# A fused attention and projection kernel: the projection's first weights split on other engines, and another order inside a head

## The chip, the cores and the metric

The kernel runs on one core of a Trainium2 chip. The metric is the device time of one execution in microseconds (us), the median of three runs.

## The reference

Attention over 32 (batch, head) pairs with queries averaged in pairs, then a projection, a softmax-weighted activation, a layer norm and a second projection:

```python
q_pool = q.reshape(B, H, S // 2, 2, D).mean(axis=3)          # B, H, S, D = 4, 8, 1152, 64
scores = np.matmul(q_pool, k.transpose(0, 1, 3, 2)) / np.sqrt(D)
scores = scores - np.max(scores, axis=-1, keepdims=True)
attn = np.exp(scores)
attn = attn / (np.sum(attn, axis=-1, keepdims=True) + 1e-09)
x = np.matmul(attn, v)                                       # heads joined: 2304 rows x 512
h = x @ w_in                                                 # w_in: 512 x 1024
e = np.exp(h - np.max(h, axis=-1, keepdims=True))
solu = h * e / (np.sum(e, axis=-1, keepdims=True) + 1e-9)
mu, var = np.mean(solu, axis=-1, keepdims=True), np.var(solu, axis=-1, keepdims=True)
out = ((solu - mu) / np.sqrt(var + 1e-6) * g_ln) @ w_out     # w_out: 1024 x 512
```

## The kernel before

The 32 heads are passed through a software pipeline: in each turn every engine works on parts of up to five heads, in an order of its own that is written out in its function `step(n)`; semaphores join the engines. For one head TensorE computes 14 score tiles for the row maxima (`score_for_max`, reduced by VectorE), nine score tiles in two halves each (`score`), and 15 parts of the product with the values (`weigh_values`). ScalarE takes the exponential of each of the nine tiles twice, rounded to 16 bits and in full; VectorE subtracts the two for five tiles, GpSimd for four (`low_part`), and the two score buffers are given back by that. ScalarE also places the transposed keys and queries, GpSimd splits k, q and v into high and low parts. The projection that follows multiplies high and low parts of x and of the weights; `split_w` on VectorE makes both parts of w_in (four tiles of 128x1024) in turn 30, while head 31 is scored, and `begin_projections` puts the first tiles of the projection into the last turns. Head h's first exponentials wait for its scores; w_out is loaded when the scores of head 30 are done. The turns 4 to 27 are a hardware loop with four turns in its body; the last turns are written out.

Of the kernel before, what the change touches and what calls it, by code (L numbers as in the profile page):

```python
# [33 lines left out]
def build(nc, q, k, v, w_in, w_out, g_ln, out):  # L34
# [35 lines left out]
    FH = DFF // 2  # L70

# [11 lines left out]
    with keep:  # L83
# [341 lines left out]
        def _(pool):  # L425
# [98 lines left out]

            def begin_projections(n, part):

                if part == 0 and last_head(n):
                    pool.wait_ge(k_turned, NCH * HEADS)
                    pool.wait_ge(q_turned, NCH * HEADS // 2)
                    pool.wait_ge(x_stored, H)  # L530
                    fetch(tile(0))
                if part == 1 and last_head(n):
                    fetch(tile(1))
                if part == 2 and last_head(n, 1):
                    take_rstd(tile(0))

            def step(n):

                low_part(n - 1, 2)
                low_part(n - 1, 3)  # L540
                split_v(n)
                split_k(n + 3)
                low_part(n, 0)
                if n.j % 2 == 0:
                    split_q(n + 4)
                begin_projections(n + 1, 0)
                low_part(n, 1)
                begin_projections(n + 1, 1)
                begin_projections(n, 2)

# [13 lines left out]
        def _(act):  # L564
# [88 lines left out]

            def high_of_w_out(c):
# [8 lines left out]
            def begin_projections(n, part):  # L663
# [5 lines left out]
                if part == 2 and last_head(n):  # L669
                    place_x(tile(1))  # L670
                if part in (10, 11, 12, 13) and last_head(n):
                    high_of_w_out(part - 10)

            def step(n):

                exp_full(n + 1, 0)
                begin_projections(n, 0)
                begin_projections(n, 10)
                if n.j % 2 == 1:
                    place_q(n + 3, 1)  # L680
                exp_high(n + 1, 1)
                exp_full(n + 1, 1)
                if n.j % 2 == 1:
                    place_q(n + 3, 2)
                exp_high(n + 1, 2)
                exp_full(n + 1, 2)
                exp_high(n + 1, 3)
                exp_full(n + 1, 3)
                exp_high(n + 1, 4)
                exp_full(n + 1, 4)  # L690
                place_k(n + 3, 0)
                exp_high(n + 1, 5)
                exp_full(n + 1, 5)
                place_k(n + 3, 1)
                exp_high(n + 1, 6)
                exp_full(n + 1, 6)
                move_first_maxima(n + 2)
                exp_high(n + 1, 7)
                begin_projections(n, 11)
                begin_projections(n, 2)  # L700
                exp_full(n + 1, 7)
                place_k(n + 3, 2)
                exp_high(n + 1, 8)
                begin_projections(n, 1)
                begin_projections(n, 12)
                exp_full(n + 1, 8)
                if n.j % 2 == 0:
                    place_q(n + 4, 0)
                exp_high(n + 2, 0)
                begin_projections(n, 13)  # L710
# [34 lines left out]
        def _(dve):  # L745
# [147 lines left out]
            def split_w(t):  # L893

                if t == 0:
                    dve.wait_ge(w_loaded, 16 * KD)
                    dve.wait_ge(q_turned, NCH * HEADS // 2)
                raw = w_in_raw[:, t, :]
                nc.vector.tensor_copy(wi_high[:, t, :], raw).then_inc(w_high_done, 1)
                dve.wait_ge(w_high_done, t + 1)  # L900
                nc.vector.tensor_tensor(wi_low[:, t, :], raw, wi_high[:, t, :].bitcast(fp32),
                                        ALU.subtract).then_inc(wi_ready, 1)

# [7 lines left out]
            def begin_projections(n, part):  # L911

                if part in (6, 7, 8, 9) and last_head(n, -1):
                    split_w(part - 6)
# [11 lines left out]
            def step(n):  # L926

                begin_projections(n, 6)
                low_part(n + 1, 0)
                reduce_scores(n + 2, 7)  # L930
                reduce_scores(n + 2, 8)
                begin_projections(n, 2)
                begin_projections(n, 7)
                row_vmax(n + 2)
                begin_projections(n, 10)
                reduce_scores(n + 2, 9)
                reduce_scores(n + 2, 10)
                low_part(n + 1, 2)
                begin_projections(n, 8)
                reduce_scores(n + 2, 11)  # L940
                reduce_scores(n + 2, 12)
                begin_projections(n, 11)
                low_part(n + 1, 4)
                begin_projections(n, 9)
                reduce_scores(n + 2, 13)
                finish_max(n + 2)
                reduce_scores(n + 3, 0)
                begin_projections(n, 3)
                begin_projections(n, 4)
                reduce_scores(n + 3, 1)  # L950
                begin_projections(n, 12)
                reduce_scores(n + 3, 2)
                low_part(n + 1, 6)
                reduce_scores(n + 3, 3)
                reduce_scores(n + 3, 4)
                begin_projections(n, 13)
                scale_of_v(n + 2)
                begin_projections(n, 14)
                begin_projections(n, 15)
                reduce_scores(n + 3, 5)  # L960
                begin_projections(n, 16)
                low_part(n + 1, 8)
                begin_projections(n, 17)
                normalize(n)
                begin_projections(n + 1, 5)
                reduce_scores(n + 3, 6)
# [40 lines left out]
        def _(pe):  # L1007
# [173 lines left out]
            def step(n):  # L1181

                begin_projections(n - 1, 1)
                score(n, 4)
                score(n, 5)
                begin_projections(n - 1, 2)
                begin_projections(n - 1, 3)
                score_for_max(n + 1, 9)
                score(n, 6)
                score(n, 7)  # L1190
                score_for_max(n + 1, 10)
                turn_k(n + 2, 0)
                weigh_values(n - 1, 3)
                weigh_values(n - 1, 4)
                score(n, 8)
                score(n, 9)
                score_for_max(n + 1, 11)
                score_for_max(n + 1, 12)
                weigh_values(n - 1, 5)
                weigh_values(n - 1, 6)  # L1200
                weigh_values(n - 1, 7)
                score(n, 10)
                score(n, 11)
                score_for_max(n + 1, 13)
                turn_k(n + 2, 1)
                weigh_values(n - 1, 8)
                weigh_values(n - 1, 9)
                score(n, 12)
                score_for_max(n + 2, 0)
                score(n, 13)  # L1210
                weigh_values(n - 1, 10)
                score_for_max(n + 2, 1)
                score(n, 14)
                score(n, 15)
                score_for_max(n + 2, 2)
                begin_projections(n + 1, 0)
                turn_k(n + 2, 2)
                score_for_max(n + 2, 3)
                score(n, 16)
                score(n, 17)  # L1220
                weigh_values(n - 1, 11)
                weigh_values(n - 1, 12)
                score_for_max(n + 2, 4)
                weigh_values(n - 1, 13)
                weigh_values(n - 1, 14)
                bound_v(n + 1)
                score_for_max(n + 2, 5)
                if n.j % 2 == 1:
                    turn_q(n + 3, 0)
# [4 lines left out]
                score_for_max(n + 2, 7)  # L1234
                begin_projections(n, 4)
                score(n + 1, 3)
                if n.j % 2 == 1:
                    turn_q(n + 3, 1)
                weigh_values(n, 0)
                weigh_values(n, 1)  # L1240
                weigh_values(n, 2)
                score_for_max(n + 2, 8)
# [58 lines left out]
```

## Time and profile before

| | before |
|---|---|
| median of 3 runs | 718.93 us (717.83 to 722.02) |
| the profiled execution | 719.07 us, span 717.3 us |
| TensorE busy (PE) | 670.3 us, 93% |
| VectorE busy (DVE) | 570.9 us, 80% |
| ScalarE busy (ACT) | 463.2 us, 65% |
| GpSimd busy (POOL) | 408.6 us, 57% |
| TensorE in the chain that ended last | 64% |
| VectorE in the chain that ended last | 18% |

The span is that of one profiled execution. Attention fills it up to about 477 us, the projection the rest. A busy share over the whole span mixes the two stages, so the stages are read one by one.

### The profile page before, as it was taken

To read this page: it belongs to the slowest core of one execution; us is meant where nothing else is said; L and a number is where in the kernel's file an instruction comes from. 1 tells how busy PE (TensorE), PEld (TensorE's weight loads), DVE (VectorE), ACT (ScalarE), POOL (GpSimd) and SP (SyncE) were. 2 spreads that over 40 slices of the span, in tenths; PEclk is the share of its full clock that TensorE was granted. 3 is DMA by queue.
4 is the path that set the end of the run, shared out by engine and by line. 5 is a ranking of instruction groups with operands and counts; after the bars stand their busy time and mean duration, and the time that the engine had idled before them with its cause. 6 is when DMAs were issued, how large, how long until landed. Compare 5 with 4: busy or idle time off the path is not lost.

```text
span 717.3 us, 20757 instructions
## 1 busy us (share of the span) xinstructions
PE 670.3 (93%) x7176; PEld 589.5 (82%) x7176; DVE 570.9 (80%) x1152; ACT 463.2 (65%) x842; POOL 408.6 (57%) x375
## 2 busy tenths in 40 slices
PE   4789999999999999999999999888999999999996
PEld 3588888889889889898898898776888888888884
DVE  8779998999999999999999989867656565667552
ACT  2578988789889889898898898753222222223321
POOL 5489898797898898988988975621100101010000
PEclk9999999999999999999999999979999999999999
DMA  5655665566466566657666743411010101010011
GB/s 178 169 128 124 154 154 119 126 146 153 117 143 155 134 129 153 148 116 156 167 163 170 162 93 72 127 39 31 16 31 15 29 15 29 15 29 16 18 27 29
DMA packets 92100, 71.61 MB, mean 100 GB/s; under 512 B 67872, under 2 KB 67872, under 8 KB 92064
## 3 DMA queue, kind: packets, MB, share of 16 engines
q1 hardware_dynamic: 91840, 71.12, 43.2%
q8 instruction: 23, 0.38, 0.2%
q14 instruction: 13, 0.11, 0.0%
q10 hardware_dynamic: 224, 0.00, 0.0%
HBM read 32.51 MB, written 4.72 MB: 52 GB/s over the span
## 4 chain that ended last, share of the span: by engine, by line
PE 64%; DVE 18%; issue 7%; ACT 3%; DMA 3%; SPq 3%; DVEq 1%; POOL 0%; POOLq 0%; ACTq 0%
PE h_ps L1153 13%; PE y_ps L1280 12%; PE st_ps L1093 9%; PE smax_ps L1070 7%; PE st_ps L1094 7%; DVE chunk_max L787 6%; DVE p_low L817 4%; PE pv_ps L1118 4%; PE pv_ps L1123 3%; PE pv_ps L1119 3%; DVE p_low L813 3%; SPq L344 3%; DMA qT<-neg_max 2%; PE zt_ps L1260 2%; PE tr_ps L1024 2%
## 5 line engine op out<-in xcount | busy, mean ns | idle before, releaser
L787 DVE TENSOR_REDUCE chunk_max<-smax_ps 128x1 f32<-128x384 f32 (+1 forms) x442 | 228.8, 536 | 25.1 <-PE smax_ps L1070 23.0
L606 ACT ACTIVATE p_high<-st_ps 128x576 f16<-128x576 f32 x288 | 187.9, 653 | 55.4 <-PE st_ps L1094 52.5
L502 POOL TENSOR_TENSOR p_low<-p_pool,p_high 128x576 f16<-128x576 f32 x128 | 177.2, 1397 | 50.4 <-ACT p_pool L626 50.4
L1118 PE MATMUL pv_ps<-v_parts,p_high 128*128 128x65 f16 x1440 | 150.9, 195 | 3.4 <-DVE x_all L853 2.3
L1119 PE MATMUL pv_ps<-v_parts,p_high 128*128 128x64 f16 x1440 | 148.9, 193 | 0.0
L1118 PEld LDWEIGHTS pv_ps<-v_parts,p_high 128*128 128x128 f16 x1440 | 124.6, 99 | 17.9 <-issue 3.9
L523 POOL TENSOR_TENSOR rstd<-spread,neg_half 128x1 f32<-128x1 f32 x18 | 9.9, 551 | 209.8 <-DVE spread L879 209.8
L1119 PEld LDWEIGHTS pv_ps<-v_parts,p_high 128*128 128x128 f16 x1440 | 127.4, 98 | 0.0
L1123 PE MATMUL pv_ps<-v_parts,p_low 128*128 128x65 f16 x1152 | 126.2, 195 | 0.0
L1123 PEld LDWEIGHTS pv_ps<-v_parts,p_low 128*128 128x128 f16 x1152 | 107.9, 98 | 0.0
L1093 PE MATMUL st_ps<-qT,odd_kT 128*128 128x288 f32 x288 | 89.9, 325 | 11.2 <-DVE p_low L817 6.6
L1093 PE MATMUL st_ps<-qT,even_kT 128*128 128x288 f32 x288 | 90.2, 325 | 6.2 <-DMA qT<-neg_max 2.6
L626 ACT ACTIVATE p_pool<-st_ps 128x576 f32<-128x576 f32 x128 | 84.1, 657 | 2.8 <-POOL p_low L502 2.7
L1094 PE MATMUL st_ps<-qT,even_kT 128*128 128x288 f32 x288 | 82.0, 296 | 0.0
L1094 PE MATMUL st_ps<-qT,odd_kT 128*128 128x288 f32 x288 | 81.9, 297 | 0.0
L817 DVE TENSOR_TENSOR p_low<-st_ps,p_high 128x576 f16<-128x576 f32 x96 | 72.0, 750 | 8.5 <-ACT st_ps L614 7.4
L1070 PE MATMUL smax_ps<-odd_kT,qT_max 128*128 128x384 f32 x192 | 74.0, 387 | 0.4 <-DVE chunk_max L787 0.3
L1070 PE MATMUL smax_ps<-even_kT,qT_max 128*128 128x384 f32 x186 | 71.4, 388 | 1.4 <-DVE chunk_max L787 1.3
L1093 PEld LDWEIGHTS st_ps<-qT,odd_kT 128*128 128x128 f32 x288 | 54.9, 191 | 18.2 <-DVE p_low L817 10.5
L813 DVE TENSOR_TENSOR p_low<-p_dve,p_high 128x576 f16<-128x576 f32 x64 | 64.4, 1007 | 1.4 <-ACT p_dve L626 1.4
L1093 PEld LDWEIGHTS st_ps<-qT,even_kT 128*128 128x128 f32 x288 | 54.7, 190 | 13.0 <-DVE p_low L817 6.1
L614 ACT ACTIVATE st_ps<-st_ps 128x576 f32<-128x576 f32 x96 | 62.7, 653 | 0.0
(106 smaller groups left out, 1567.3 us busy)
## 6 DMA issues: line engine op xcount, KB each, us to landing
k_raw<-in_k SPq DMA_DIRECT2D x32, 288.0 KB, 3.5
q_raw<-in_q SPq DMA_DIRECT2D x16, 576.0 KB, 4.2
v_raw<-in_v SPq DMA_DIRECT2D x32, 288.0 KB, 2.9
qT<-qT SPq DMA_DIRECT2D x16, 288.0 KB, 3.8
even_kT<-even_kT SPq DMA_DIRECT2D x16, 288.0 KB, 3.2
k_pair<-even_kT SPq DMA_DIRECT2D x32, 144.0 KB, 3.7
odd_kT<-odd_kT SPq DMA_DIRECT2D x16, 288.0 KB, 3.3
k_pair<-odd_kT SPq DMA_DIRECT2D x32, 144.0 KB, 3.5
```

The source lines that it names most:

```text
L502: nc.gpsimd.tensor_tensor(low_of(r, t), p_pool[:, s, :], high_of(r, t), ALU.subtract).then_inc(pool_low, 1)
L606: nc.scalar.activation(high_of(r, t).rearrange("p (g c) -> p g c", g=2), scores_of(n, t), ACT.Exp, scale=SM_SCALE)
L787: nc.vector.reduce_max(chunk_max[:, m.j % 2, j, c:c + 1], maxima_bank(m, o)[:, 0:wide], AX.X).then_inc(smax_reduced, 1)
L817: nc.vector.tensor_tensor(low, scores_of(n, t), high, ALU.subtract).then_inc(dve_low, 1)
L1070: nc.tensor.matmul(maxima_bank(m, o)[:, 0:CW if j < FULL else KH // 2], qT_max[:, m.j % UH, j * P:(j + 1) * P], keys, start=True, stop=Tru ...
L1093: nc.tensor.matmul(bank, kT_both[r][:, keys], qT_both[:, s, queries], start=True, stop=False)
L1094: last = nc.tensor.matmul(bank, kT_one[r][:, keys], qT_one[:, s, queries], start=False, stop=True)
L1118: nc.tensor.matmul(sums, high, v_parts[:, r, t, D:VW], start=(t == 0), stop=False)
L1119: last = nc.tensor.matmul(sums[:, 0:D], high, v_parts[:, r, t, 0:D], start=False, stop=(t == KT - 1 and j == FULL))
L1123: last = nc.tensor.matmul(sums, low, v_parts[:, r, t, D:VW], start=False, stop=(t == KT - 1))
L1153: last = nc.tensor.matmul(h_ps[x.j % 2][:, cols], a[:, part], w[:, t, cols], start=(t == 0 and e == 0), stop=(t == KD - 1 and e == 2))
L1280: last = nc.tensor.matmul(y_ps[:, :], a[:, part], w[:, t, :], start=(t == 0 and e == 0), stop=(t == KF - 1 and e == 2))
```

## The change

VectorE's `split_w` is gone. ScalarE now makes the high parts of w_in, one tile in each of turns 28 and 29 and two in turn 30 (`W_IN_HIGH`), and GpSimd the low parts, two in turn 29 and two in turn 30 (`W_IN_LOW`). All engines' orders inside a turn are rewritten: ScalarE's, VectorE's and GpSimd's turns begin at another point of the cycle, GpSimd splits q after its second low part instead of before it, ScalarE places q's middle third ahead of the next head's first exponential, VectorE does `normalize` and the last low part ahead of two more maxima, and TensorE's matmuls of a turn are interleaved anew. `high_of_w_out` begins while head 31's exponentials run instead of after them, and so does `place_x` of the first tile.

```diff
--- before.py
+++ after.py
@@ -68,6 +68,7 @@
     TILES = B * SQ // P
     WHOLE = B * FULL
     FH = DFF // 2
+    W_IN_HIGH, W_IN_LOW = (-3, -2, -1, -1), (-2, -2, -1, -1)
 
 
     POOL_LO = [1, 3, 5, 7]
@@ -522,6 +523,12 @@
                 pool.wait_ge(spread_done, x.count(lambda t: t + 1))
                 nc.gpsimd.tensor_tensor(rstd[:, :], spread[:, :], neg_half[:, :], ALU.pow).then_inc(rstd_done, 1)
 
+            def low_of_w_in(t):
+
+                pool.wait_ge(w_high_done, t + 1)
+                nc.gpsimd.tensor_tensor(wi_low[:, t, :], w_in_raw[:, t, :], wi_high[:, t, :].bitcast(fp32),
+                                        ALU.subtract).then_inc(wi_ready, 1)
+
             def begin_projections(n, part):
 
                 if part == 0 and last_head(n):
@@ -529,6 +536,8 @@
                     pool.wait_ge(q_turned, NCH * HEADS // 2)
                     pool.wait_ge(x_stored, H)
                     fetch(tile(0))
+                if part in (6, 7, 8, 9) and last_head(n, W_IN_LOW[part - 6]):
+                    low_of_w_in(part - 6)
                 if part == 1 and last_head(n):
                     fetch(tile(1))
                 if part == 2 and last_head(n, 1):
@@ -536,17 +545,21 @@
 
             def step(n):
 
-                low_part(n - 1, 2)
-                low_part(n - 1, 3)
-                split_v(n)
-                split_k(n + 3)
-                low_part(n, 0)
+                begin_projections(n + 1, 0)
+                low_part(n, 1)
                 if n.j % 2 == 0:
                     split_q(n + 4)
-                begin_projections(n + 1, 0)
-                low_part(n, 1)
+                begin_projections(n, 6)
                 begin_projections(n + 1, 1)
+                low_part(n, 2)
+                begin_projections(n, 8)
+                begin_projections(n, 7)
+                low_part(n, 3)
+                split_v(n + 1)
+                split_k(n + 4)
+                low_part(n + 1, 0)
                 begin_projections(n, 2)
+                begin_projections(n, 9)
 
             attention(pool, step)
 
@@ -651,6 +664,13 @@
                 nc.scalar.activation(e_sb[:, :], h_ps[x.j % 2][:, :], ACT.Exp, bias=h_negmax[:, :],
                                      accum_out=e_sum[:, :]).then_inc(h_exped, 1)
 
+            def high_of_w_in(t):
+
+                if t == 0:
+                    act.wait_ge(w_loaded, 16 * KD)
+                    act.wait_ge(q_turned, NCH * HEADS // 2)
+                nc.scalar.activation(wi_high[:, t, :], w_in_raw[:, t, :], ACT.Copy).then_inc(w_high_done, 1)
+
             def high_of_w_out(c):
 
                 if c == 0:
@@ -668,46 +688,52 @@
                     exp_h(tile(0))
                 if part == 2 and last_head(n):
                     place_x(tile(1))
+                if part in (6, 7, 8, 9) and last_head(n, W_IN_HIGH[part - 6]):
+                    high_of_w_in(part - 6)
                 if part in (10, 11, 12, 13) and last_head(n):
                     high_of_w_out(part - 10)
 
             def step(n):
 
-                exp_full(n + 1, 0)
+                if n.j % 2 == 0:
+                    place_q(n + 2, 2)
                 begin_projections(n, 0)
+                begin_projections(n, 6)
+                exp_high(n, 2)
+                exp_full(n, 2)
+                exp_high(n, 3)
+                exp_full(n, 3)
+                exp_high(n, 4)
+                begin_projections(n, 7)
+                exp_full(n, 4)
                 begin_projections(n, 10)
+                begin_projections(n, 8)
+                place_k(n + 2, 0)
+                exp_high(n, 5)
+                exp_full(n, 5)
+                place_k(n + 2, 1)
+                exp_high(n, 6)
+                exp_full(n, 6)
+                move_first_maxima(n + 1)
+                exp_high(n, 7)
+                exp_full(n, 7)
+                place_k(n + 2, 2)
+                exp_high(n, 8)
+                exp_full(n, 8)
+                begin_projections(n, 11)
+                begin_projections(n, 2)
+                begin_projections(n, 1)
+                if n.j % 2 == 1:
+                    place_q(n + 3, 0)
+                begin_projections(n, 9)
                 if n.j % 2 == 1:
                     place_q(n + 3, 1)
+                begin_projections(n, 12)
+                exp_high(n + 1, 0)
+                begin_projections(n, 13)
+                exp_full(n + 1, 0)
                 exp_high(n + 1, 1)
                 exp_full(n + 1, 1)
-                if n.j % 2 == 1:
-                    place_q(n + 3, 2)
-                exp_high(n + 1, 2)
-                exp_full(n + 1, 2)
-                exp_high(n + 1, 3)
-                exp_full(n + 1, 3)
-                exp_high(n + 1, 4)
-                exp_full(n + 1, 4)
-                place_k(n + 3, 0)
-                exp_high(n + 1, 5)
-                exp_full(n + 1, 5)
-                place_k(n + 3, 1)
-                exp_high(n + 1, 6)
-                exp_full(n + 1, 6)
-                move_first_maxima(n + 2)
-                exp_high(n + 1, 7)
-                begin_projections(n, 11)
-                begin_projections(n, 2)
-                exp_full(n + 1, 7)
-                place_k(n + 3, 2)
-                exp_high(n + 1, 8)
-                begin_projections(n, 1)
-                begin_projections(n, 12)
-                exp_full(n + 1, 8)
-                if n.j % 2 == 0:
-                    place_q(n + 4, 0)
-                exp_high(n + 2, 0)
-                begin_projections(n, 13)
 
             attention(act, step)
 
@@ -890,17 +916,6 @@
                 nc.vector.tensor_tensor(xT_low[:, :], xt_ps[:, :], xT_high[:, :].bitcast(fp32),
                                         ALU.subtract).then_inc(x_low_done, 1)
 
-            def split_w(t):
-
-                if t == 0:
-                    dve.wait_ge(w_loaded, 16 * KD)
-                    dve.wait_ge(q_turned, NCH * HEADS // 2)
-                raw = w_in_raw[:, t, :]
-                nc.vector.tensor_copy(wi_high[:, t, :], raw).then_inc(w_high_done, 1)
-                dve.wait_ge(w_high_done, t + 1)
-                nc.vector.tensor_tensor(wi_low[:, t, :], raw, wi_high[:, t, :].bitcast(fp32),
-                                        ALU.subtract).then_inc(wi_ready, 1)
-
             def low_of_w_out(t):
 
                 dve.wait_ge(wo_high_done, t + 1)
@@ -910,8 +925,6 @@
 
             def begin_projections(n, part):
 
-                if part in (6, 7, 8, 9) and last_head(n, -1):
-                    split_w(part - 6)
                 if part in range(10, 10 + KF) and last_head(n):
                     low_of_w_out(part - 10)
                 if part == 2 and last_head(n):
@@ -925,45 +938,41 @@
 
             def step(n):
 
-                begin_projections(n, 6)
-                low_part(n + 1, 0)
-                reduce_scores(n + 2, 7)
-                reduce_scores(n + 2, 8)
+                reduce_scores(n + 3, 0)
                 begin_projections(n, 2)
-                begin_projections(n, 7)
-                row_vmax(n + 2)
                 begin_projections(n, 10)
-                reduce_scores(n + 2, 9)
-                reduce_scores(n + 2, 10)
-                low_part(n + 1, 2)
-                begin_projections(n, 8)
-                reduce_scores(n + 2, 11)
-                reduce_scores(n + 2, 12)
+                reduce_scores(n + 3, 1)
                 begin_projections(n, 11)
-                low_part(n + 1, 4)
-                begin_projections(n, 9)
-                reduce_scores(n + 2, 13)
-                finish_max(n + 2)
-                reduce_scores(n + 3, 0)
                 begin_projections(n, 3)
                 begin_projections(n, 4)
-                reduce_scores(n + 3, 1)
                 begin_projections(n, 12)
+                low_part(n + 1, 6)
                 reduce_scores(n + 3, 2)
-                low_part(n + 1, 6)
                 reduce_scores(n + 3, 3)
-                reduce_scores(n + 3, 4)
                 begin_projections(n, 13)
                 scale_of_v(n + 2)
                 begin_projections(n, 14)
+                reduce_scores(n + 3, 4)
+                low_part(n + 1, 8)
+                normalize(n)
                 begin_projections(n, 15)
+                begin_projections(n, 16)
                 reduce_scores(n + 3, 5)
-                begin_projections(n, 16)
-                low_part(n + 1, 8)
+                reduce_scores(n + 3, 6)
+                low_part(n + 2, 0)
+                reduce_scores(n + 3, 7)
+                reduce_scores(n + 3, 8)
+                row_vmax(n + 3)
+                reduce_scores(n + 3, 9)
+                reduce_scores(n + 3, 10)
+                low_part(n + 2, 2)
+                reduce_scores(n + 3, 11)
+                reduce_scores(n + 3, 12)
                 begin_projections(n, 17)
-                normalize(n)
+                low_part(n + 2, 4)
+                reduce_scores(n + 3, 13)
+                finish_max(n + 3)
                 begin_projections(n + 1, 5)
-                reduce_scores(n + 3, 6)
 
             attention(dve, step)
 
@@ -1181,68 +1190,68 @@
             def step(n):
 
                 begin_projections(n - 1, 1)
-                score(n, 4)
-                score(n, 5)
+                score(n, 6)
+                score_for_max(n + 1, 9)
+                score(n, 7)
+                score_for_max(n + 1, 10)
                 begin_projections(n - 1, 2)
                 begin_projections(n - 1, 3)
-                score_for_max(n + 1, 9)
-                score(n, 6)
-                score(n, 7)
-                score_for_max(n + 1, 10)
-                turn_k(n + 2, 0)
-                weigh_values(n - 1, 3)
                 weigh_values(n - 1, 4)
+                weigh_values(n - 1, 5)
                 score(n, 8)
                 score(n, 9)
                 score_for_max(n + 1, 11)
+                turn_k(n + 2, 0)
+                weigh_values(n - 1, 6)
                 score_for_max(n + 1, 12)
-                weigh_values(n - 1, 5)
-                weigh_values(n - 1, 6)
-                weigh_values(n - 1, 7)
                 score(n, 10)
                 score(n, 11)
+                weigh_values(n - 1, 7)
+                weigh_values(n - 1, 8)
                 score_for_max(n + 1, 13)
                 turn_k(n + 2, 1)
-                weigh_values(n - 1, 8)
-                weigh_values(n - 1, 9)
+                score_for_max(n + 2, 0)
                 score(n, 12)
-                score_for_max(n + 2, 0)
                 score(n, 13)
-                weigh_values(n - 1, 10)
                 score_for_max(n + 2, 1)
                 score(n, 14)
                 score(n, 15)
+                turn_k(n + 2, 2)
+                weigh_values(n - 1, 9)
+                weigh_values(n - 1, 10)
+                begin_projections(n + 1, 0)
                 score_for_max(n + 2, 2)
-                begin_projections(n + 1, 0)
-                turn_k(n + 2, 2)
-                score_for_max(n + 2, 3)
                 score(n, 16)
                 score(n, 17)
+                score_for_max(n + 2, 3)
                 weigh_values(n - 1, 11)
                 weigh_values(n - 1, 12)
-                score_for_max(n + 2, 4)
                 weigh_values(n - 1, 13)
                 weigh_values(n - 1, 14)
                 bound_v(n + 1)
+                if n.j % 2 == 1:
+                    turn_q(n + 3, 0)
+                score_for_max(n + 2, 4)
                 score_for_max(n + 2, 5)
                 if n.j % 2 == 1:
-                    turn_q(n + 3, 0)
+                    turn_q(n + 3, 1)
                 score_for_max(n + 2, 6)
                 score(n + 1, 0)
                 score(n + 1, 1)
                 score(n + 1, 2)
-                score_for_max(n + 2, 7)
                 begin_projections(n, 4)
                 score(n + 1, 3)
                 if n.j % 2 == 1:
-                    turn_q(n + 3, 1)
+                    turn_q(n + 3, 2)
                 weigh_values(n, 0)
                 weigh_values(n, 1)
+                begin_projections(n, 5)
                 weigh_values(n, 2)
+                score_for_max(n + 2, 7)
+                weigh_values(n, 3)
                 score_for_max(n + 2, 8)
-                begin_projections(n, 5)
-                if n.j % 2 == 1:
-                    turn_q(n + 3, 2)
+                score(n + 1, 4)
+                score(n + 1, 5)
 
             attention(pe, step)
```

## Rows read from the trace of the kernel before

**Rows 1.** Windows: stretch, length, busy us (instructions) of PE, PEld, DVE, ACT, POOL; clock, DMA share, GB/s.
```profile
320.00:440.00 120.00, 116.37 (x1649) 106.20 (x1648) 110.88 (x245) 105.42 (x195) 102.14 (x89) 1.00 0.64 146
460.00:470.00 10.00, 7.49 (x96) 7.00 (x97) 9.86 (x13) 5.77 (x10) 5.74 (x5) 0.83 0.71 226
```

**Rows 2.** Timeline of turn 30 and after: start, us, engine, line, operation [idle before].
```profile
461.10 0.69 DVE L899 CAST wi_high<-w_in_raw 128x1024 fp32r<-128x1024 f32 x1
461.82 2.14 DVE L901 TENSOR_TENSOR wi_low<-w_in_raw,wi_high 128x1024 fp32r<-128x1024 f32 x1
463.88 0.74 DVE L817 TENSOR_TENSOR p_low<-st_ps,p_high 128x576 f16<-128x576 f32 x1
...
464.68 0.40 PE L1093 MATMUL st_ps<-qT,odd_kT 128*128 128x288 f32 x1 [2.21 <-DVE p_low L817]
...
474.61 0.69 ACT L614 ACTIVATE st_ps<-st_ps 128x576 f32<-128x576 f32 x1
```

**Rows 3.** Windows of PE alone: stretch, length, busy us (instructions), granted clock, DMA share, GB/s.
```profile
466.00:467.00 1.00, 1.00 (x20) 0.50 1.07 389
```

## The prediction

> Inside attention TensorE is the limit: between 320 and 440 us it is busy 116.4 of 120 us at the full clock [rows 1]. Only the missing 3.6 us can be won there by another order, some 11 us over the whole attention at that rate. At its end the limit is another one. VectorE splits w_in between the low parts of head 31; it is busy 9.86 of 10 us from 460 on, TensorE only 7.49 at a granted clock of 0.83 [rows 1]. One such split, 0.69 and 2.14 us, stands ahead of the low part that gives back a score buffer, and TensorE waits 2.21 us for it [rows 2]; afterwards its clock is granted at 0.50, the lower level [rows 3].
>
> The change takes about 11 us of splits off VectorE in that head. What is left binds it elsewhere: ScalarE's 18 exponentials, which start every 0.54 us, need 9.8 us, and with x placed and the first w_out tiles some 11.7 us, an estimate. Head 31 took from 460.3 to 475.3 us, 15.0 us, the last exponential ending there [rows 2]. So up to 3.3 us go. The exit stays: last exponential, low part, normalize, first product with head 31's values, and probably another dip of the clock there.
>
> The moved work costs little. ScalarE's four high parts, about 4 us, lie in turns in which it has a tenth or more of its time free, and GpSimd's low parts, about 9 us, come after its splits of k and q have ended. The new order keeps the matmuls the same. I count 2 us won over the 28 regular heads: normalize ahead of more maxima frees the accumulator sooner, but the two transposes of q close together can wait for ScalarE on every other head. Sum: 718.9 - 3.3 - 2 = 713.6 us.
>
> The strongest way to the other side: the new order makes TensorE wait 0.3 us more in every head for a score or maxima buffer, 9 us in all, against 3 won at the end, and the kernel takes 725 us.
>
> I predict 713.6 us, range 706 to 721; chances 0.55 faster, 0.30 within 0.5%, 0.15 slower.

## The result and the profile after

The runs of the kernel before are those made beside the changed one.

| | before | changed |
|---|---|---|
| median | 719.58 us (717.83 to 722.02, 4 runs) | 729.09 us (726.89 to 730.33, 4 runs) |
| ratio to the kernel before | 1 | 1.0118 (95% interval 1.0090 to 1.0146) |
| span of the profiled execution | 717.3 us | 726.5 us |
| TensorE in the chain that ended last | 64% | 46% |
| VectorE in that chain | 18% | 20% |
| "issue" in that chain | 7% | 14% |

"Issue" is time in which an engine of the chain waited for nothing that the profile shows. The ratio is the recorded one, with its interval; the quotient of the two medians alone would be 1.0132.

The kernel became slower. The head of the changed kernel's page shows how little the sums over the span say: every engine is busy about as long as before, VectorE 8 us longer (579.3 us against 570.9).

```profile
PE 671.6 (92%) x7176; PEld 587.1 (81%) x7176; DVE 579.3 (80%) x1144; ACT 459.8 (63%) x846; POOL 413.0 (57%) x379
```

The windows that answer to [rows 1], of the changed kernel, with the same columns:

```profile
320.00:440.00 120.00, 113.99 (x1597) 103.59 (x1596) 112.12 (x234) 101.48 (x191) 99.70 (x86) 1.00 0.62 143
...
460.00:470.00 10.00, 9.37 (x116) 8.27 (x115) 7.85 (x16) 8.14 (x15) 5.40 (x7) 0.85 0.25 44
...
480.00:490.00 10.00, 6.56 (x118) 5.72 (x118) 5.37 (x10) 7.28 (x13) 5.67 (x4) 1.00 0.26 53
490.00:500.00 10.00, 10.00 (x125) 8.64 (x124) 5.18 (x10) 4.25 (x7) 0.00 (x0) 1.00 0.01 2
```

In the regular stretch TensorE is less busy than before and gets fewer matmuls done in 120 us, while VectorE is busier: 112.12 us against 110.88.

**Where the time went.** One instruction ends each head: the write of `x_all` in `normalize`. Its starts, taken as marks from VectorE's timeline of both traces, divide the span:

| stretch (from one x_all write to another) | before | changed | difference |
|---|---|---|---|
| head 8 to 24, sixteen regular heads | 220.97 | 229.62 | +8.65 |
| head 24 to 27, and all up to head 8 | 42.00 and 171.69 | 42.85 and 171.58 | +0.74 |
| head 27 to 29 | 26.03 | 30.32 | +4.29 |
| head 29 to 31 | 31.96 | 24.66 | -7.30 |
| head 31 to the end | 224.65 | 227.47 | +2.82 |
| whole span | 717.3 | 726.5 | +9.2 |

A regular head takes 220.97 / 16 = 13.81 us before and 229.62 / 16 = 14.35 us after, 0.54 us more. That is the body of the loss. The last heads do bring something, 7.30 us, and give back 4.29 us ahead of it and 2.82 us behind it.

**What is longer in a regular head.** The groups of VectorE in those sixteen heads; the columns are count, busy us, mean ns of one, idle time before. Of the kernel before:

```profile
L787 DVE TENSOR_REDUCE chunk_max<-smax_ps 128x1 f32<-128x384 f32 (+1 forms) x224 | 116.2, 537 | 10.6 <-PE smax_ps L1070 10.1
...
L813 DVE TENSOR_TENSOR p_low<-p_dve,p_high 128x576 f16<-128x576 f32 x32 | 32.4, 1014 | 0.0
...
L795 DVE COPY chunk_max<-chunk_max 64x2 f32<-64x2 f32 x16 | 5.4, 340 | 0.5
```

Of the changed kernel:

```profile
L813 DVE TENSOR_REDUCE chunk_max<-smax_ps 128x1 f32<-128x384 f32 (+1 forms) x224 | 112.7, 535 | 4.8 <-PE smax_ps L1079 1.9 <-issue 1.4
L839 DVE TENSOR_TENSOR p_low<-p_dve,p_high 128x576 f16<-128x576 f32 x32 | 39.7, 1239 | 1.4 <-ACT p_dve L639 1.2
...
L821 DVE COPY chunk_max<-chunk_max 64x2 f32<-64x2 f32 x16 | 10.1, 632 | 0.6
```

The counts are equal, and two groups take longer for each instruction: the low parts whose two inputs lie both in SBUF (1.014 to 1.239 us, 7.3 us in sixteen heads), and a copy of 64x2 numbers in `finish_max` (0.340 to 0.632 us, 4.7 us). VectorE's busy time in these heads grows from 205.39 to 216.31 us, 0.68 us a head. The idle time ahead of the maxima halves: VectorE now waits less for TensorE, and TensorE more for it. TensorE's waits for VectorE's maxima between 171 and 400 us (us in total, times, longest; PEld is the loading of weights), of the kernel before:

```profile
PEld smax_ps L1070 <- DVE chunk_max L787: 1.9, 8, 0.2
```

Of the changed kernel:

```profile
PEld smax_ps L1079 <- DVE chunk_max L813: 9.9, 28, 0.6
...
PE smax_ps L1079 <- DVE chunk_max L813: 3.6, 12, 0.3
```

Why a copy of two numbers a partition takes almost a microsecond is seen when VectorE's and GpSimd's timelines are laid side by side. VectorE of the changed kernel, a head without a split of q:

```profile
304.75 1.87 DVE L839 TENSOR_TENSOR p_low<-p_dve,p_high 128x576 f16<-128x576 f32 x1
...
308.52 0.95 DVE L821 COPY chunk_max<-chunk_max 64x2 f32<-64x2 f32 x1
309.59 0.17 DVE L826 TENSOR_REDUCE neg_max<-chunk_max 128x5 f32<-128x20 f32 x1
...
310.63 0.75 DVE L839 TENSOR_TENSOR p_low<-p_dve,p_high 128x576 f16<-128x576 f32 x1
```

GpSimd of the changed kernel in the same stretch:

```profile
304.72 3.04 POOL L503 TENSOR_TENSOR p_low<-p_pool,p_high 128x576 f16<-128x576 f32 x2
308.14 1.29 POOL L503 TENSOR_TENSOR p_low<-p_pool,p_high 128x576 f16<-128x576 f32 x1 [0.39 <-ACT p_pool L639]
```

The copy starts at 308.52 inside a GpSimd instruction and ends at 309.47 us, just behind that one's end (308.14 + 1.29 = 309.43). The low part at 304.75 starts 0.03 us after a GpSimd one and takes 1.87 us; the like one at 310.63, with nothing of GpSimd beside it, 0.75 us. The tiny reduction at 309.59 stays at 0.17 us. In the kernel before, the same two instructions of a head without a split of q took 1.12 and 0.42 us:

```profile
300.13 1.12 DVE L813 TENSOR_TENSOR p_low<-p_dve,p_high 128x576 f16<-128x576 f32 x1
...
303.24 0.42 DVE L795 COPY chunk_max<-chunk_max 64x2 f32<-64x2 f32 x1
```

These are not chosen cases. In the whole trace of the changed kernel 32 of the 64 low parts with two SBUF inputs took more than 0.85 us, and every one of them ended 0.61 to 0.62 us behind the end of a GpSimd instruction; 27 of the 32 copies took more than 0.27 us, and every one ended 0.02 to 0.03 us behind such an end. In the kernel before 29 low parts and 19 copies did, at the same distances: the collisions were there already, but fewer and shorter.

The Trainium skill, page "SBUF — State Buffer", section "Who interferes with whom", says that VectorE and GpSimd share one pair of ports, that it is held for a whole instruction, that copies in a two-port mode need it, that `tensor_tensor` with two SBUF inputs contends for it with a GpSimd instruction that reads SBUF, and that `tensor_reduce` on this chip never does. The trace agrees: 0.95 us for the copy, 1.87 for the subtraction, 0.17 for the reduction. In which mode the copy ran, the trace does not tell.

### The profile page after: what moved, and what is told of

It reads as the page before. It is cut to its first block, busy times and chain, and to the rows that moved or that the text cites. A ratio compares the mean times of both kernels' runs of the same rounds, so it can differ in the third digit from the quotient of the medians.

```text
span 726.5 us, 20763 instructions
## 1 busy us (share of the span) xinstructions
PE 671.6 (92%) x7176; PEld 587.1 (81%) x7176; DVE 579.3 (80%) x1144; ACT 459.8 (63%) x846; POOL 413.0 (57%) x379
## 4 chain that ended last, share of the span: by engine, by line
PE 46%; DVE 20%; issue 14%; ACT 10%; DMA 3%; SPq 3%; POOL 2%; DVEq 1%; ACTq 0%; POOLq 0%
PE h_ps L1162 12%; PE y_ps L1289 12%; DVE chunk_max L813 7%; PE st_ps L1102 4%; PE smax_ps L1079 4%; PE st_ps L1103 4%; ACT p_high L619 4%; DVE p_low L843 3%; SPq L345 2%; DVE p_low L839 2%; PE zt_ps L1269 2%; PE pv_ps L1127 2%; ACT p_dve L639 2%; DMA qT<-neg_max 2%; PE pv_ps L1132 2%
## 5 line engine op out<-in xcount | busy, mean ns | idle before, releaser
L813 DVE TENSOR_REDUCE chunk_max<-smax_ps 128x1 f32<-128x384 f32 (+1 forms) x442 | 222.7, 535 | 14.5 <-PE smax_ps L1079 9.3
L619 ACT ACTIVATE p_high<-st_ps 128x576 f16<-128x576 f32 x288 | 190.2, 660 | 63.1 <-PE st_ps L1103 62.5
L1127 PE MATMUL pv_ps<-v_parts,p_high 128*128 128x65 f16 x1440 | 148.4, 194 | 4.8 <-DVE x_all L879 4.0
L1128 PE MATMUL pv_ps<-v_parts,p_high 128*128 128x64 f16 x1440 | 146.5, 193 | 0.0
L1127 PEld LDWEIGHTS pv_ps<-v_parts,p_high 128*128 128x128 f16 x1440 | 122.5, 98 | 20.7 <-issue 5.7
L1128 PEld LDWEIGHTS pv_ps<-v_parts,p_high 128*128 128x128 f16 x1440 | 125.5, 97 | 0.0
L1102 PE MATMUL st_ps<-qT,odd_kT 128*128 128x288 f32 x288 | 84.6, 310 | 4.2 <-DVE p_low L843 2.4
L1102 PE MATMUL st_ps<-qT,even_kT 128*128 128x288 f32 x288 | 84.5, 310 | 3.7 <-DMA qT<-neg_max 1.6
L639 ACT ACTIVATE p_pool<-st_ps 128x576 f32<-128x576 f32 x128 | 86.8, 678 | 0.0
L839 DVE TENSOR_TENSOR p_low<-p_dve,p_high 128x576 f16<-128x576 f32 x64 | 76.4, 1194 | 10.6 <-ACT p_dve L639 10.5
L1103 PE MATMUL st_ps<-qT,even_kT 128*128 128x288 f32 x288 | 81.4, 299 | 0.0
L1103 PE MATMUL st_ps<-qT,odd_kT 128*128 128x288 f32 x288 | 80.1, 295 | 0.0
L1079 PE MATMUL smax_ps<-odd_kT,qT_max 128*128 128x384 f32 x192 | 71.3, 388 | 3.2 <-DVE chunk_max L813 3.1
```

Of the source, the lines that this page charges most:

```text
L619: nc.scalar.activation(high_of(r, t).rearrange("p (g c) -> p g c", g=2), scores_of(n, t), ACT.Exp, scale=SM_SCALE)
L639: nc.scalar.activation(p32.rearrange("p (g c) -> p g c", g=2), scores_of(n, t), ACT.Exp, scale=SM_SCALE).then_inc(exped, 1)
L813: nc.vector.reduce_max(chunk_max[:, m.j % 2, j, c:c + 1], maxima_bank(m, o)[:, 0:wide], AX.X).then_inc(smax_reduced, 1)
L839: nc.vector.tensor_tensor(low, p_dve[:, IN_SBUF.index(t), :], high, ALU.subtract).then_inc(dve_low, 1)
L1079: nc.tensor.matmul(maxima_bank(m, o)[:, 0:CW if j < FULL else KH // 2], qT_max[:, m.j % UH, j * P:(j + 1) * P], keys, start=True, stop=Tru ...
L1102: nc.tensor.matmul(bank, kT_both[r][:, keys], qT_both[:, s, queries], start=True, stop=False)
```

## The experiments

Heads are measured as above, between the x_all writes of heads 8 and 24. All ratios are to the kernel before, run on the same chip.

### One line of VectorE's order put back

```diff
                 reduce_scores(n + 3, 4)
+                reduce_scores(n + 3, 5)
                 low_part(n + 1, 8)
                 normalize(n)
...
-                reduce_scores(n + 3, 5)
```

> The changed kernel with one line of VectorE's order put back: the sixth maximum (reduce_scores 5) again ahead of the last low part and normalize, so the next head's third-tile low part starts one reduction (0.5 us) earlier after normalize. Theory A (VectorE's operations on two SBUF tensors and its SBUF copy wait for GpSimd operations that overlap them; in the changed kernel the third tile's low part starts together with a GpSimd low part and takes 1.87 us in every other head against 0.75 without overlap): this phase returns, the mean of that group (1.24 us now, 1.01 before) and of the copy (0.63 now, 0.34 before) falls at least half of the way, and the kernel ends 4 to 10 us under the changed one, ratio to the kernel before 0.998 to 1.006. Theory B (the transposes of q set close together, and ScalarE's waits for them, cost the time): no change, 1.012 within 0.003. Theory C (the low part and normalize were put ahead for a reason): slower than 1.012.

Measured: 729.18 us, ratio 1.0143 (1.0115 to 1.0172); a head 14.33 us. The waits did shrink. VectorE's groups of this kernel between 171 and 400 us:

```profile
L839 DVE TENSOR_TENSOR p_low<-p_dve,p_high 128x576 f16<-128x576 f32 x32 | 36.0, 1126 | 2.6 <-ACT p_dve L639 2.4
...
L821 DVE COPY chunk_max<-chunk_max 64x2 f32<-64x2 f32 x16 | 4.0, 248 | 0.6
```

Yet the heads did not get shorter and the ratio lies where theory B had it (no change), so theory A in its simple form (VectorE's busy time is the time of the head) fell here. Theory B is tested by itself below. The move also puts the last low part and `normalize` behind a reduction of some 0.5 us; heads with a split of q, 13.85 to 14.49 us in the changed kernel, were 14.3 to 14.4 us here, and in the others 14.3 stood against 14.34 and 14.76. What was won in one head was lost in the next. Which wait carries it was not isolated.

### The copy written as a reduction

```diff
-                nc.vector.tensor_copy(chunk_max[0:HALF, m.j % 2, FULL, 2:4],
-                                      chunk_max[HALF:P, m.j % 2, FULL, 0:2]).then_inc(halves_met, 1)
+                nc.vector.reduce_max(chunk_max[0:HALF, m.j % 2, FULL, 2:4],
+                                     chunk_max[HALF:P, m.j % 2, FULL, 0:2].unsqueeze(2), AX.X).then_inc(halves_met, 1)
```

> The changed kernel with the 64x2 copy in VectorE's finish_max written as a maximum over one element, the same values. The reductions from SBUF (row maximum of v, 0.746 us) show the same time in both traces whatever GpSimd does, the copy took 0.27 to 0.95 us. Theory A expects the copy's time to go from 0.63 us on average to some 0.2, a saving of 0.3 to 0.45 us a head on VectorE, which is busy 94% of the regular heads: 5 to 12 us of the whole, ratio 0.995 to 1.005. Theory B expects no change beyond 0.3%.

Measured: 720.80 us, ratio 1.0023 (0.9998 to 1.0049), 8.3 us under the changed kernel by the medians and 6.8 us by the two ratios, as each was run beside the kernel before at another time; a head (396.55 - 171.36) / 16 = 14.07 us. The group of this kernel between 171 and 400 us:

```profile
L821 DVE TENSOR_REDUCE chunk_max<-chunk_max 64x2 f32<-64x2 f32 x16 | 2.4, 151 | 0.6
```

The same numbers are moved, and no engine's order differs; the instruction alone no longer waits for GpSimd, 0.15 us instead of 0.63. The head gave back 0.28 us of these 0.48. This stands on the chain from the maxima to the next head's scores, as the changed kernel's chain of waits shows; its columns are start, us, what:

```profile
308.52 0.96 DVE chunk_max L821
309.59 0.19 DVE neg_max L826
309.79 0.52 SPq L345
...
312.29 1.82 DMA qT<-neg_max
314.11 0.21 issue
314.32 0.40 PE st_ps L1102
```

So theory A holds for the copy, in a better form: a wait behind GpSimd costs where it stands in the chain. One limit: of the 0.48 us taken off the copy in each head, 0.19 us (0.340 to 0.151) is a wait that the kernel before has as well, and the kernel before was not run with this edit. Not all of the 8.3 us is therefore a cost that the change brought.

### The transposes of q spread again

On TensorE:

```diff
-                if n.j % 2 == 1:
-                    turn_q(n + 3, 0)
                 score_for_max(n + 2, 4)
                 score_for_max(n + 2, 5)
                 if n.j % 2 == 1:
-                    turn_q(n + 3, 1)
+                    turn_q(n + 3, 0)
...
                 score(n + 1, 3)
                 if n.j % 2 == 1:
-                    turn_q(n + 3, 2)
+                    turn_q(n + 3, 1)
...
                 score_for_max(n + 2, 8)
+                if n.j % 2 == 1:
+                    turn_q(n + 3, 2)
```

On ScalarE:

```diff
-                if n.j % 2 == 1:
-                    place_q(n + 3, 1)
...
                 exp_full(n + 1, 0)
+                if n.j % 2 == 1:
+                    place_q(n + 3, 1)
```

> The changed kernel with the three transposes of q on TensorE and their placements on ScalarE again spread as in the kernel before. Theory B (TensorE's waits for ScalarE's placement of q, 8.2 us in 16 heads, and ScalarE's for the transposes, 4.3 us, cost the time): these waits go to under 1 us and the kernel is 4 to 9 us faster than the changed one, ratio 1.000 to 1.006. Theory A (VectorE's waits behind GpSimd): those waits go too, but VectorE stays slow and the ratio stays 1.009 to 1.014.

Measured: 729.79 us, ratio 1.0139 (1.0099 to 1.0178). TensorE's waits for the placement of q, 8.2 us in the changed kernel, are gone from its list, ScalarE's for the transposes fall from 4.3 to 1.2 us, and nothing is won. VectorE's low parts stay at 1.221 us and its copy at 0.581 us. Theory B fell: theory A's range held.

### The split of w_in alone moved

Every order as in the kernel before; `split_w` is gone from VectorE, ScalarE makes the high parts in heads 29 and 30, GpSimd the low parts in heads 29 to 31.

On ScalarE, whose parts 6 and 7 act in turn 28 and 8 and 9 in turn 29:

```diff
                 exp_full(n + 1, 4)
+                begin_projections(n, 6)
+                begin_projections(n, 8)
...
                 exp_full(n + 1, 8)
+                begin_projections(n, 7)
+                begin_projections(n, 9)
```

On GpSimd, whose parts 6 to 9 act in turns 29, 30, 31 and 31:

```diff
                 low_part(n - 1, 2)
+                begin_projections(n, 7)
+                begin_projections(n, 8)
...
                 low_part(n, 0)
+                begin_projections(n, 9)
...
                 low_part(n, 1)
+                begin_projections(n, 6)
```

On VectorE:

```diff
-                if part in (6, 7, 8, 9) and last_head(n, -1):
-                    split_w(part - 6)
```

> The kernel before with the split of w_in alone moved to ScalarE (high parts, heads 29 and 30) and GpSimd (low parts, heads 29 to 31), every other order as before. If the forecast's account of the last heads holds, head 31 takes 11.7 to 12.5 us instead of 15.0 and the kernel ends 2 to 4 us earlier, ratio 0.994 to 0.998. If the moved work costs what the changed kernel shows in heads 28 and 29 (4.3 us longer than their like of before), the ratio is 1.000 to 1.003. The regular heads stay at 13.81 us in both.

Measured: 722.46 us, ratio 1.0044 (1.0018 to 1.0071): the kernel gets slower, by more than either theory gave it, though the interval reaches into the second one's range. Head 31 got shorter as the first theory has it: from its first score at 467.45 to the end of its last exponential at 479.55 it took 12.1 instead of 15.0 us. By the marks, from head 29 to 31 the move wins 5.7 us (31.96 to 26.24), but from head 27 to 29 it loses 5.0 us (26.03 to 31.03).

Head 28 lost 1.1 us of this (13.58 to 14.65), and there the copy collides. VectorE's timeline of this kernel:

```profile
444.12 2.26 DVE L821 COPY chunk_max<-chunk_max 64x2 f32<-64x2 f32 x1
```

and GpSimd's:

```profile
443.98 2.38 POOL L529 TENSOR_TENSOR wi_low<-w_in_raw,wi_high 128x1024 fp32r<-128x1024 f32 x1 [0.85 <-ACT wi_high L672]
```

The copy of two numbers a partition waits until the split of a whole weight tile is done. Head 29 lost 3.9 us (12.45 to 16.38), and that is no collision but GpSimd's own order: its second split waits for ScalarE's high part, GpSimd's last low part of head 29 stands behind it, and TensorE waited 2.5 us for that one.

```profile
451.26 2.38 POOL L529 TENSOR_TENSOR wi_low<-w_in_raw,wi_high 128x1024 fp32r<-128x1024 f32 x1 [3.65 <-ACT wi_high L672]
453.59 1.28 POOL L503 TENSOR_TENSOR p_low<-p_pool,p_high 128x576 f16<-128x576 f32 x1
```

This profile also holds an accident that tests theory A without any edit. Head 26 runs the order of the kernel before, as no edited line acts there. In the kernel before, VectorE's and GpSimd's low parts started at nearly the same time, VectorE's 0.04 us earlier:

```profile
411.05 0.75 DVE L813 TENSOR_TENSOR p_low<-p_dve,p_high 128x576 f16<-128x576 f32 x1
```

```profile
411.09 3.09 POOL L502 TENSOR_TENSOR p_low<-p_pool,p_high 128x576 f16<-128x576 f32 x2
```

Here VectorE had waited 0.1 us longer for ScalarE (0.43 us at 408.31, before 0.33 us) and started 0.06 us behind GpSimd's (411.44). From there everything fell on GpSimd's instructions:

```profile
411.50 1.84 DVE L839 TENSOR_TENSOR p_low<-p_dve,p_high 128x576 f16<-128x576 f32 x1
...
415.24 1.29 DVE L821 COPY chunk_max<-chunk_max 64x2 f32<-64x2 f32 x1
...
418.34 1.82 DVE L839 TENSOR_TENSOR p_low<-p_dve,p_high 128x576 f16<-128x576 f32 x1
```

The three instructions took 0.75, 0.17 and 0.75 us in the kernel before. That head took 16.07 us, in the profile of the kernel before 14.11 us. A shift of 0.1 us decides whether these instructions collide.

It also limits what this run says of the move itself. Of the 2.5 us by which this profiled span is longer than that of the kernel before, 2.0 lie in head 26; the stretches from head 27 to the end come out only 0.2 us longer. Whether the other executions of this kernel had that head too was not seen.

### The copy as a reduction, and the split of q ahead again

On top of the reduction, in GpSimd's order:

```diff
             def step(n):
+                if n.j % 2 == 0:
+                    split_q(n + 4)
                 begin_projections(n + 1, 0)
                 low_part(n, 1)
-                if n.j % 2 == 0:
-                    split_q(n + 4)
```

> The changed kernel with the 64x2 copy written as a reduction (14.07 us a regular head, 14.35 with the copy, 13.81 in the kernel before), and GpSimd's split of q again ahead of its second low part instead of behind it. With the copy gone the low part of the seventh tile still takes 1.57 us in every other head, the one in which it lies over GpSimd's q_parts subtraction, and that of the third tile 1.87 us in the others. Theory A (these waits behind GpSimd make the rest of the 0.26 us a head): the seventh tile's falls to some 0.8 us in all heads, the group's mean from 1.21 to about 1.0 us, the heads to 13.8 to 13.95 us and the kernel 3 to 7 us further, ratio to the kernel before 0.993 to 0.999. Theory B (the q transposes set close together make the rest): the ratio stays 1.000 to 1.005. If the low parts get shorter and the heads do not, the rest lies in VectorE's or TensorE's order itself.

Measured: 717.83 us, ratio 0.9990 (0.9975 to 1.0005), 3.0 us under the kernel with the reduction alone by the medians and 2.4 us by the ratios. The two intervals overlap, so the whole times alone do not separate the kernels; the heads of the two profiles do, (392.17 - 168.59) / 16 = 13.97 us against 14.07. The low part of the seventh tile fell less than expected, and only by what it overlaps less:

```profile
289.81 1.33 DVE L839 TENSOR_TENSOR p_low<-p_dve,p_high 128x576 f16<-128x576 f32 x1 [0.30 <-ACT p_dve L639]
...
298.49 1.88 DVE L839 TENSOR_TENSOR p_low<-p_dve,p_high 128x576 f16<-128x576 f32 x1
```

The heads where it fell from 1.57 to 1.33 us went from 13.85 to 13.95 us down to 13.64 us; the others, where the third tile's still takes 1.88 us, stayed at 14.30 us. The forecast of 0.8 us for that instruction was wrong, that of the heads about right on average.

### The copy as a reduction, and the transposes of q spread

The two edits from above in one kernel.

> The changed kernel with the 64x2 copy written as a reduction, and the three transposes of q and their placements spread as in the kernel before. Theory B: with VectorE's copy out of the way the waits between TensorE and ScalarE over q (8.2 us of TensorE in 16 heads) bind; without them the heads go to 13.8 to 13.95 us, ratio 0.993 to 0.999. Theory A: no gain, 14.0 to 14.2 us a head, ratio 1.000 to 1.006.

Measured: 724.03 us, ratio 1.0071 (1.0043 to 1.0098); a head 14.12 us. Also with the copy out of the way nothing is won by taking away the waits over q: without them the kernel is no faster than with them (1.0023, 14.07 us a head). Theory B fell a second time. The test is not quite clean, as the low parts took 1.260 us on average here and 1.209 us with the waits: the shift changed the collisions too.

## Why the prediction was wrong

The forecast was 713.6 us, faster, from 706 to 721; measured were 729.09 us, 1.18% slower.

**The main cause.** The new order of the work inside a head lets two kinds of VectorE instructions run into GpSimd's, the subtractions with both inputs in SBUF and a small copy inside SBUF: each waits until GpSimd's instruction is over. (The copy started at 308.52 us ended at 309.47, the GpSimd instruction over it at 309.43. In the whole trace every copy of more than 0.27 us, 27 of 32, ended 0.02 to 0.03 us behind a GpSimd instruction.) In sixteen regular heads these subtractions went from 1.014 to 1.239 us on average and the copy, of 64x2 numbers, from 0.340 to 0.632 us, VectorE's busy time from 12.84 to 13.52 us a head, and the head from 13.81 to 14.35 us. With nothing changed but that copy written as a one-element maximum, which took 0.151 us, the kernel fell from 729.09 to 720.80 us (from 1.0118 to 1.0023 times the kernel before) and the head to 14.07 us; 0.19 of the 0.48 us taken off the copy are a wait that the kernel before has too, so not all of this is the change's. With GpSimd's split of q put back ahead of a low part besides, it reached 717.83 us and 13.97 us a head. And where no order differed at all, collisions alone made a head longer: in head 26 of a run with only the split of w_in moved, which acts later, three of these instructions took 1.84, 1.29 and 1.82 us instead of 0.75, 0.17 and 0.75, and the head 16.07 instead of 14.11 us.

**TensorE is the limit inside attention, and another order can only win there.** This is the premise that failed. TensorE was busy 116.4 of 120 us, but VectorE 110.9 in the same window, and it stands on the chain from the maxima over the DMA of the maxima to the next scores. VectorE's slack was small: with 0.68 us more of work in a head the head became 0.54 us longer, and TensorE's weight loads and matmuls together waited 13.5 us for VectorE's maxima in sixteen heads, before 1.9. An engine at 92% beside one at 97% is a second limit, not a spare. (The 3.6 us in 120 make some 14 us over the 477 us of attention, not 11; nothing in the sum hangs on it.)

**The new order wins 2 us over 28 heads.** This is the term of the sum that failed: it lost 9.4 us up to head 27. The forecast weighed who waits for which semaphore: `normalize` ahead of more maxima, the q transposes close together. Putting the q transposes back, with their waits gone, left the kernel at 729.79 us, so they do not decide. What `normalize` ahead of the maxima does alone was not separated: with one maximum put back ahead of it the kernel stayed at 729.18 us. What the runs show to decide is in no semaphore: which VectorE instruction lies over which GpSimd instruction. The profile before had the hint: the low part of a weight tile took VectorE 2.14 us at 461.82, beside a GpSimd instruction of 461.40 to 462.88, and 1.22 us at 465.68, with GpSimd idle and the shape the same.

**The moved work costs little, as ScalarE and GpSimd have time free.** They had, and heads 28 and 29 became 4.29 us longer together, of which about 1.1 us is what the new order costs any two heads, an estimate from 0.54 us a head. GpSimd's subtraction of a 128x1024 tile takes 2.40 us, and VectorE's low part beside it took 2.87 us instead of 0.75; TensorE then waited 1.47 us for VectorE's maxima. VectorE's timeline of the changed kernel, and GpSimd's:

```profile
454.35 2.87 DVE L839 TENSOR_TENSOR p_low<-p_dve,p_high 128x576 f16<-128x576 f32 x1
```

```profile
454.21 2.40 POOL L529 TENSOR_TENSOR wi_low<-w_in_raw,wi_high 128x1024 fp32r<-128x1024 f32 x1
```

The split moved alone, in the old order, gave 722.46 us, 0.44% slower than before. There heads 28 and 29 lost 5.0 us: 1.1 in head 28, where the copy took 2.26 us beside such a subtraction, and 3.9 in head 29, where GpSimd's own last low part stood behind a split that had to wait 3.65 us for ScalarE. The forecast priced the moved work by the free time of the engine that received it, and neither on its neighbour nor by its place in that engine's order.

**Up to 3.3 us go in head 31.** Right in its mechanism, and near in its size: VectorE's splits were what held the score buffers. From the write of head 29's result to that of head 30's, which holds head 31's exponentials, 15.78 us became 12.84 us, 2.9 us less. The 18 exponentials with the work beside them ran from 474.24 to 486.04 us, 11.8 us, where 11.7 was estimated; before they ran from 461.14 to 475.30 us, 14.2 us. The forecast set its 11.7 us of exponentials against 15.0 us counted from the first score at 460.30; like against like the term is 2.5 us, and 2.4 were measured.

**The exit stays, with probably another dip of the clock.** It did not stay. In the kernel before the clock was granted at 0.50, the lower level, from 477 to 482 us, after TensorE had stood still for 2.30 us; in the changed one TensorE stood still there too, for 2.21 us, and the clock stayed at 1.00 from 480 to 500 us. Why is not shown. The changed kernel has its dips elsewhere, at 0.50 from 460 to 462 us and from 508 to 510 us. From the result of head 30 to that of head 31 it took 11.82 instead of 16.18 us, 4.4 us that the sum did not have. Of these, 2.4 us fall before the projection's first maximum, which came 9.95 us behind head 30's result before (476.47 to 486.42) and 7.57 us now (487.21 to 494.78): about what five microseconds at half the clock cost, 2.5 us, an estimate. The other 2.0 us are work that stands behind head 31's result now, as told next.

**What the sum left out.** Behind head 31's result VectorE in the changed kernel first makes three low parts of w_out, which `step` now has behind `normalize`. The rows show it, from VectorE's timeline of the changed kernel:

```profile
499.03 0.49 DVE L879 TENSOR_TENSOR x_all<-pv_ps,rdenom 128x320 f32<-128x320 f32 x1
499.44 2.07 DVE L922 SCALAR_TENSOR_TENSOR wo_low<-w_out_raw,g_sb,wo_high 128x512 fp32r<-128x512 f32 x3
501.42 0.15 DVE L896 TENSOR_SCALAR e_sum<-e_sum 128x1 f32<-128x1 f32 x1
```

Before, the projection's first `e_sum` came 0.41 us after that result (492.65 to 493.06), here 2.39 us: 2.0 of the 2.82 us lost behind head 31. They are no loss of their own. Before, six such low parts (4.12 us) stood ahead of head 31's result, now three do (2.12 us): the 2.0 us lost behind it are the 2.0 us won ahead of it. Nothing was run on this; it is read from the two timelines, as is the clock at 0.87 between 500 and 510 us, which may hold the rest.

**The strongest way to the other side** was the right kind of case (0.3 us more in every head, 725 us), named for TensorE's waits on buffers; it was 0.54 us, and what made VectorE late for those buffers was another cause.

**What stays open.** The kernel with one reduction put ahead of `normalize` had VectorE's copy at 0.248 us and its low parts at 1.126 us, and still took 14.33 us a head. So the collisions carry much of the loss of the order as changed, but taking them away by another shift of the order does not by itself give the time back, and which wait takes their place was not found. The low parts, 0.46 us of a head's 0.68 us more of VectorE's time, were never freed of their collisions in any run. The kernel before was not run with the copy written as a maximum, so 717.83 us, level with it (ratio 0.9990), is not the changed order made equal to the old one. The last 0.16 us a head (13.97 against 13.81) was not tested; the third tile's low part at 1.88 us in every other head is the likely holder, only argued, and VectorE's and TensorE's new orders as such are a rival.

## What to carry to other kernels

Before moving work to an engine that has time free, look at which instructions of its neighbour it will lie over: here GpSimd's and VectorE's SBUF work excluded each other, and the price appeared in a copy of two numbers that took up to 2.26 us. When an instruction's mean rises while its shape and count stay, lay the two engines' timelines side by side. If the small instruction stands in the chain, give it a form that does not collide; here that one line was worth 8.3 us of 729.

## What the runs showed of the hardware that had not been expected

- VectorE's copy of 64x2 numbers took from 0.16 to 2.26 us, and when longer ended where the GpSimd instruction beside it ended (309.47 and 309.43 us; 446.38 and 446.36 us). The same transfer as a reduction was at 0.15 us on average in three kernels.
- The subtraction with two SBUF inputs, 128x576, took 0.75 us alone and up to 2.87 us beside GpSimd; the one with an input in PSUM kept 0.75 us on average in every kernel.
- It goes both ways: GpSimd's sum of q took 1.94 us on average in the order of before and 1.42 us in the changed one. In the kernel before, the one that started at 314.61 us took 1.95 us, beside a low part of VectorE from 313.87 to 315.28 us.
- A shift of 0.1 us decided over a collision: with VectorE's low part 0.04 us ahead of GpSimd's it took 0.75 us, with it 0.06 us behind, 1.84 us.
